# Attention and two expert layers in one kernel: order of clears, scatters and first loads at the entries into the experts

**Profile.** How to read it: one execution, slowest core, us unless ns; L and a number is a source line. 1 busy time by engine, 2 the same in 40 slices (tenths; PEclk the granted TensorE clock), 3 DMA queues, 4 the chain that set the end, 5 groups by cost and what they waited for, 6 DMA issues and landing times.

```text
span 1138.1 us, 22000 instructions
## 1 busy us (share of the span) xinstructions
PE 1093.4 (96%) x7757; PEld 916.7 (81%) x7757; DVE 740.7 (65%) x1706; ACT 531.8 (47%) x945; POOL 452.8 (40%) x339
## 2 busy tenths in 40 slices
PE   7999999999999999999779999999699999999996
PEld 6777777777777777777578999999589999999995
DVE  7767767887778777785436777676445655555641
ACT  3566655555655555564124444444143434353420
POOL 0768877677877788677600000000000000001000
PEclk8999999999999999999899999999799999999998
DMA  5272225223322233211649014447384281241100
GB/s 130 66 229 74 63 74 147 74 69 92 102 64 73 74 94 93 76 33 39 220 159 366 28 37 177 170 173 273 134 322 132 111 317 54 58 156 37 46 10 15
DMA packets 74397, 132.59 MB, mean 117 GB/s; under 512 B 11040, under 2 KB 29472, under 8 KB 74320
## 3 DMA queue, kind: packets, MB, share of 16 engines
q10 hardware_dynamic: 26240, 69.22, 16.8%
q1 hardware_dynamic: 43424, 50.58, 16.6%
q0 software_dynamic: 4656, 11.79, 3.0%
HBM read 106.12 MB, written 19.24 MB: 110 GB/s over the span
## 4 chain that ended last, share of the span: by engine, by line
PE 86%; DVE 5%; issue 2%; DMA 2%; POOL 2%; ACTq 1%; ACT 1%; SPq 0%; DVEq 0%; POOLq 0%
PE PS L734 20%; PE PS L587 13%; PE PS L556 9%; PE PS L504 8%; PE PS L566 7%; PE PS L571 7%; PE PS L751 6%; PE PS L747 6%; PE PS L748 6%; DVE W2L L1142 2%; PE PS L622 1%; PE PS L600 1%; PE PS L766 1%; POOL arena_a L446 1%; DMA moe<-xs 1%
## 5 line engine op out<-in xcount | busy, mean ns | idle before, releaser
L446 POOL TENSOR_TENSOR arena_a<-arena_a,arena_p 128x576 f32<-128x576 f32 x224 | 332.9, 1486 | 86.6 <-ACT arena_p L850 63.8
L1037 DVE TENSOR_REDUCE mx<-PS 128x1 f32<-128x384 f32 (+1 forms) x480 | 246.8, 551 | 110.6 <-PE PS L556 106.7
L734 PE MATMUL PS<-moe,W 128*128 128x128 f32 x2432 | 281.3, 277 | 1.6 <-ACT moe L936 1.6
L734 PEld LDWEIGHTS PS<-moe,W 128*128 128x128 f32 x2432 | 278.4, 193 | 4.0 <-ACT moe L936 2.2
L850 ACT ACTIVATE arena_p<-PS 128x576 f32<-128x576 f32 x288 | 187.7, 653 | 135.7 <-PE PS L571 135.1
L566 PE MATMUL PS<-QHT,KA 128*128 128x288 f32 x576 | 187.1, 329 | 0.0
L556 PE MATMUL PS<-KA,QHT 128*128 128x384 f32 (+1 forms) x480 | 176.1, 368 | 1.8 <-DVE mx L1037 1.8
L571 PE MATMUL PS<-QLT,KB 65*128 65x288 f32 x576 | 171.3, 301 | 0.3 <-ACT QLT L861 0.3
L822 ACT CAST W2H<-W2R 128x1024 fp32r<-128x1024 f32 x148 | 144.3, 1048 | 52.7 <-PE PS L751 39.7
L1142 DVE TENSOR_TENSOR W2L<-W2R,W2H 128x1024 fp32r<-128x1024 f32 x144 | 166.5, 1219 | 1.4 <-ACT W2H L822 1.4
L587 PE MATMUL PS<-arena_p,arena_a 128*64 128x288 f32 x1152 | 160.5, 414 | 0.0
(11 more groups left out here) (174 smaller groups left out, 1138.8 us busy)
## 6 DMA issues: line engine op xcount, KB each, us to landing
W<-in_moe_w ACTq DMA_DIRECT2D x16, 2048.0 KB, 15.0
W2R<-in_moe_w ACTq DMA_DIRECT2D x16, 2048.0 KB, 9.8
moe<-xs SPq DMA_DIRECT2D x40, 258.0 KB, 2.7
arena_a<-in_k SPq DMA_DIRECT2D x32, 288.0 KB, 2.9
arena_a<-in_v SPq DMA_DIRECT2D x32, 288.0 KB, 2.8
KB<-KA SPq DMA_DIRECT2D x32, 288.0 KB, 3.1
arena_a<-in_q SPq DMA_DIRECT2D x32, 256.0 KB, 3.2
xs<-padrow SPq DMA_DIRECT2D x8, 258.0 KB, 3.3
```

The costliest lines, as they stand in the source:

```text
L446: nc.gpsimd.tensor_tensor(Acc[u], Acc[u], P[u][:, t, :], ALU.add).then_inc(acc_step, 1)
L734: last = nc.tensor.matmul(PS[:, HB + f // 4, (f % 4) * PN:(f % 4 + 1) * PN], W1[s][:, d, f * PN:(f + 1) * PN], xT[:, d, :], start=(d == 0) ...
L1037: vec.reduce_max(mx3[0:n, t, c:c + 1], PS[0:n, MXB + b % 2, 0:KB_], AX.X).then_inc(pr_max, 1)
```

**Old kernel.**

| what | value |
|---|---|
| time, median of 3 runs (lowest to highest) | 1141.26 us (1138.81 to 1142.6) |
| the profiled execution: time, span of its trace | 1139.82 us, 1138.1 us |
| busy share of the span: TensorE, VectorE, ScalarE, GpSimd | 96%, 65%, 47%, 40% |
| granted TensorE clock, mean | 0.981 |
| entry into layer 0, 562 to 572 us: TensorE busy, clock | 7.01 of 10 us, 0.84 |
| 572 to 590 us | 15.24 of 18 us, 0.92 |
| 600 to 630 us | 28.57 of 30 us, 1.00 |
| 630 to 700 us | 70.00 of 70 us, 1.00 |
| entry into layer 1, 815 to 832 us | 11.13 of 17 us, 0.70 |

**Task.**

```python
def _attn_ref(q, k, v):                      # q, k, v: 4 x 8 x 1152 x 64
    q_pool = q.reshape(B, H, S // 2, 2, D).mean(axis=3)
    scores = scale * np.matmul(q_pool, k.transpose(0, 1, 3, 2))
    attn = softmax(scores)                   # over 1152 keys
    return np.matmul(attn, v)                # then to x: 2304 x 512

def _moe_ref(x, w_skip, w_gate, w1, w2):     # 8 experts, 512 -> 1024 -> 512
    do_compute = x @ w_skip > 0
    e_idx = np.argmax(x @ w_gate, axis=1)    # one expert for a row
    gate_w = softmax(x @ w_gate)[e_idx]
    y = gate_w * (np.maximum(x @ w1[e_idx], 0) @ w2[e_idx])
    return x + y where do_compute, else x

def _moe2_ref(x, w_gate, w_output_gate, w1, w2):
    eom = 1 / (1 + np.exp(-(x @ w_output_gate)))
    return gate_w * eom[e_idx] * (np.maximum(x @ w1[e_idx], 0) @ w2[e_idx])
```

**Modification.**

- The last head's last two exponential tiles are not added on GpSimd; TensorE sums them along with `Acc` in `sums`.
- The last batch's positions are worked out ahead of its counts (`last_positions`), and GpSimd counts up `handed` after each of its scatters.
- Layer 0: two regions are cleared ahead of the wait for the scatters, six behind the first load is issued or on ScalarE's queue; tile 1 is loaded after those of regions 0 and 1 alone, between the clears. Layer 1: SyncE clears regions 0, 6 and 7, ScalarE 1 to 5, all ahead of the first load.
- The first tile of a layer is transposed from the ring, not from `xa` (`trans_first`).
- Two of the four pieces of the W2 split stand ahead of the copy of the next tile to `xa`, two behind it.
- The transposes of `keep_busy` at both entries are placed anew.

```diff
--- before.py
+++ after.py
@@ -251,6 +251,7 @@
         HEAD_NORM = 5
         ACCS = KT - 1
         EVEN = (KT - 1) // 2
+        DIRECT = [0] * (NH - 1) + [2]
 
         def wait(eng, s, val):
 
@@ -313,13 +314,15 @@
         t_chain = sem("t_chain")
         cnt_mm = sem("cnt_mm")
         ob_free = sem("ob_free")
-        sent = sem("sent")
+        sent, handed = sem("sent"), sem("handed")
         def pad_regions(eng, m, experts):
 
             eng.wait_ge(counts[m], 1)
             for e in experts:
                 c = eng.value_load(cnt_i[m][0:1, e:e + 1], min_val=0, max_val=N)
-                eng.dma_start(xs[ds(c + (m * E + e) * RS, PN), :], padrow[:, :]).then_inc(pads[m] if e else pad_first[m], 16)
+                eng.dma_start(xs[ds(c + (m * E + e) * RS, PN), :],
+                              padrow[:, :]).then_inc(pad_first[m] if e < FIRST_PADS[m] else pads[m], 16)
+        FIRST_PADS = (2, 1)
         NTC = 10
         WCH = 4
         SPLIT_IN = [3, 4, 5, 6]
@@ -382,27 +385,32 @@
                     load_v(h + 1)
 
             for m in range(2):
-                pad_regions(sp, m, range(1))
+                pad_regions(sp, m, range(2) if m == 0 else (0, *range(E // 2 + 2, E)))
                 sp.wait_ge(tables[m], 1)
                 tiles = sp.value_load(tend_i[m][0:1, E - 1:E], min_val=E, max_val=MAXT)
                 first = sp.value_load(row_i[m][0:1, 0:1], min_val=0, max_val=NR * RS - PN)
+
+                def load_x(i, slot):
+                    row = sp.value_load(row_i[m][0:1, ds(i, 1)], min_val=0, max_val=NR * RS - PN)
+                    sp.dma_start(xring[:, ds(slot * ROW, ROW)], xs[ds(row, PN), :]).then_inc(x_in[m], 16)
+
                 if m == 0:
                     for u in range(2):
                         sp.wait_ge(rt_scat[u], 16 * TB * (B // 2))
                 else:
                     sp.wait_ge(ob_free, 1)
-                sp.wait_ge(pad_first[m], 16)
+                sp.wait_ge(pad_first[m], 16 * FIRST_PADS[m])
                 sp.dma_start(xring[:, 0:ROW], xs[ds(first, PN), :]).then_inc(x_in[m], 16)
-                pad_regions(sp, m, range(E // 2 + 1, E))
-
-                def load_x(i, slot):
-                    row = sp.value_load(row_i[m][0:1, ds(i, 1)], min_val=0, max_val=NR * RS - PN)
-                    sp.dma_start(xring[:, ds(slot * ROW, ROW)], xs[ds(row, PN), :]).then_inc(x_in[m], 16)
-
-                sp.wait_ge(pads[m], 16 * (E - 1))
-                for n in range(1, XR):
+                if m == 0:
+                    pad_regions(sp, m, range(4, 6))
+                    sp.wait_ge(x_in[m], 16)
+                    load_x(1, 1)
+                    pad_regions(sp, m, range(6, E))
+                sp.wait_ge(pads[m], 16 * (E - FIRST_PADS[m]))
+                for n in range(2 if m == 0 else 1, XR):
                     sp.wait_ge(x_in[m], 16 * n)
                     load_x(n, n)
+                sp.wait_ge(xt_done[m], 1)
                 with sp.Fori(0, tiles - (XR - 1)) as i:
                     slot = sp.value_load(ring_i[0:1, ds(i, 1)], min_val=0, max_val=XR - 1)
                     sp.wait_ge(xa_done[m], i + 1)
@@ -436,7 +444,7 @@
                 if not has(g):
                     return
                 u = g % 2
-                for t in range(1, KT):
+                for t in range(1, KT - DIRECT[g]):
                     pool.wait_ge(exp_done, KT * g + t + 1)
                     if t == 1:
                         wait(pool, sum_done, g - 1)
@@ -468,7 +476,9 @@
                     first_w2_low(SPLIT_IN.index(h))
                 if h in SCATTER_IN:
                     scatter_rows(*SCATTER_IN[h])
-            scatter_rows(B - 1)
+            for t in range(TB):
+                scatter_rows(B - 1, [t])
+                pool.sem_inc(handed, 1)
 
 
             def scatter_tile(i):
@@ -592,13 +602,16 @@
 
             def sums(g):
 
-                pe.wait_ge(acc_step, ACCS * (g + 1))
+                pe.wait_ge(acc_step, ACCS * (g + 1) - DIRECT[g])
                 if has(g + 3):
                     pe.wait_ge(qht_out, 2 * (g + 3) + 2)
                 wait(pe, norm, HEAD_NORM * (g - 1) + 4)
-                for r in range(SG):
-                    last = nc.tensor.matmul(PS[32 * r:32 * r + 32, TR, 0:SW], ones[:, 0:32],
-                                            Acc[g % 2][:, r * SW:(r + 1) * SW], start=True, stop=True)
+                parts = [Acc[g % 2], *(P[g % 2][:, t, :] for t in range(KT - DIRECT[g], KT))]
+                for n, part in enumerate(parts):
+                    for r in range(SG):
+                        last = nc.tensor.matmul(PS[32 * r:32 * r + 32, TR, 0:SW], ones[:, 0:32],
+                                                part[:, r * SW:(r + 1) * SW],
+                                                start=(n == 0), stop=(n == len(parts) - 1))
                 last.then_inc(sum_done, 1)
 
             def back_values(g):
@@ -714,7 +727,10 @@
             pe.wait_ge(wr_in, 32)
             pe.wait_ge(rt_acc, B)
             nc.tensor.matmul(PS[0:1, 5, 0:NR], onesb[:, 0:1], Raccb[:, :], start=True, stop=True).then_inc(cnt_mm, 1)
-            keep_busy(50, TR)
+            keep_busy(28, TR)
+            for t in range(TB):
+                pe.wait_ge(handed, t + 1)
+                keep_busy(9, TR)
             for u in range(2):
                 pe.wait_ge(rt_scat[u], 16 * TB * (B // 2))
             keep_busy(24, TR)
@@ -724,6 +740,13 @@
                 pe.wait_ge(xa_done[m], i + 1)
                 for d in range(DC):
                     last = transpose(PS[:, XTB, d * PN:(d + 1) * PN], xa[:, d * PN:(d + 1) * PN])
+                last.then_inc(xt_done[m], 1)
+
+            def trans_first(m):
+
+                pe.wait_ge(x_in[m], 16)
+                for d in range(DC):
+                    last = transpose(PS[:, XTB, d * PN:(d + 1) * PN], xring[:, d * PN:(d + 1) * PN])
                 last.then_inc(xt_done[m], 1)
 
             def up(m, i, s):
@@ -774,7 +797,7 @@
 
             for m in range(2):
                 pe.wait_ge(tables[m], 1)
-                trans_x(m, 0)
+                trans_first(m)
                 start = 0
                 for e in range(E):
                     w = m * E + e
@@ -802,9 +825,11 @@
                     keep_busy(8, TR)
                     pe.wait_ge(rt_acc, start + (B + 1))
                     nc.tensor.matmul(PS[0:1, LB, 0:NR], onesb[:, 0:1], Raccb[:, :], start=True, stop=True).then_inc(cnt_mm, 1)
-                    keep_busy(20, TR)
-                    pe.wait_ge(x_in[1], 16)
-                    keep_busy(4, TR)
+                    keep_busy(30, TR)
+                    pe.wait_ge(tables[1], 1)
+                    keep_busy(12, TR)
+                    pe.wait_ge(ob_free, 1)
+                    keep_busy(30, TR)
 
 
         @block.scalar
@@ -930,7 +955,7 @@
                 if m == 0:
                     for u in range(2):
                         act.wait_ge(rt_scat[u], 16 * TB * (B // 2))
-                pad_regions(act, m, range(1, E // 2 + 1))
+                pad_regions(act, m, range(2, 4) if m == 0 else range(1, E // 2 + 2))
                 act.wait_ge(tables[m], 1)
                 act.wait_ge(xt_done[m], 1)
                 nc.scalar.copy(xT, PS[:, XTB, 0:DM].rearrange("p (c n) -> p c n", c=DC)).then_inc(xt_out[m], 1)
@@ -1133,10 +1158,10 @@
                 if ins is not None:
                     ins.then_inc(rt_chain, 1)
 
-            def w2_low(m, w, before):
+            def w2_low(m, w, before, chunks):
 
                 s = w % W2S
-                for c in range(WCH):
+                for c in chunks:
                     f = slice(c * WF, (c + 1) * WF)
                     dve.wait_ge(w_hi[m], before + (c + 1))
                     ins = vec.tensor_tensor(W2L[s][:, f, :], W2R[s][:, f, :], W2H[s][:, f, :].bitcast(f32),
@@ -1177,16 +1202,27 @@
                 body(h)
 
 
-            for done, n in enumerate([*range(8), *range(11, 17), 8, 9, 10, 17]):
+            for done, n in enumerate([*range(8), *range(11, 17), 8]):
                 route_step(B - 1, n, done)
-
-            steps = [B * RT_CHAIN]
+            steps = [(B - 1) * RT_CHAIN + 15]
 
             def then_wait(ins):
 
                 steps[0] += 1
                 ins.then_inc(rt_chain, 1)
                 dve.wait_ge(rt_chain, steps[0])
+
+            def last_positions():
+
+                T = slice((B - 1) * TB, B * TB)
+                Rf = R[:, T].rearrange("p t a e -> p t (a e)")
+                dve.wait_ge(rt_chain, steps[0])
+                then_wait(vec.tensor_tensor(Rf, Rf, Rb[:, T].rearrange("p t a e -> p t (a e)"), ALU.mult))
+                then_wait(vec.tensor_reduce(posf[:, T], Rf, AX.X, ALU.add))
+                vec.tensor_copy(posu[:, T], posf[:, T]).then_inc(rt_rows, 1)
+                then_wait(vec.tensor_tensor(Racc[0:OP, :], Racc[0:OP, :], Rsum[:, :], ALU.add))
+                vec.tensor_copy(Raccb[:, :], Racc[:, :]).then_inc(rt_acc, 1)
```

(7 more changed lines are left out.)

**Predicted.** Both expert-stage entries were taken as bound by a serial chain of transfers and small operations while TensorE idles or runs filler. First entry 3.5 us, second 5 us; 8 of 8.5 us taken: 1133.2 us, from 1129.5 to 1138.

**After the run.** Faster: a run takes 0.61% less time than it did.

| kernel | median us (lowest to highest), runs | ratio to the kernel before, 95% interval |
|---|---|---|
| before | 1140.81 (1138.81 to 1142.6), 4 | |
| changed | 1133.54 (1133.39 to 1136.18), 4 | 0.9939, 0.992 to 0.9958 |

What follows compares the result with a forecast made beforehand.

Steps and rivals of the forecast that it cites:

- The second entry: Start of the second layer's expert stage: fillers, transposes, first product and the wait behind it together win 5 us.
- product and wait as separate terms: Second entry: filler through the wait gives 2.3 us on the product; the 1.54 us wait before L751 goes as well.
- the wait to go: Second entry: the 1.54 us wait before L751 goes, as tile 1 loads ahead of the weights and the split starts without it.
- The second layer's first product: Second entry: 1.1 us of fillers behind the load and 0.6 us on transposes won; early clears may delay the load 0.5 us.
- The first entry: Start of the first layer's expert stage: sums, positions, fillers, transposes from the ring and a removed wait together win 3.5 us.
- the product would start 1.7 us earlier: First entry: first product starts some 1.1 us before 577.62, beside 0.6 us won on the sums.
- the fillers: First entry: at full clock, kept up by filler between scatters, the 24 filler transposes end before the first load lands.
- the sums on TensorE: First entry: the sums wait 1.13 us for GpSimd's last addition; with two rows summed on TensorE some 0.6 us goes.
- The wait of 1.8 us in the first layer's first tile: The 1.79 us wait before L751 goes: tile 1 no longer waits for all clears, nor half the W2 split for tile 1.
- Later waits: Behind the entries, weight issues on ScalarE's queue and VectorE at the third tile may take back part; 8 of 8.5 us taken.

Runs made afterwards that it cites:

- first profile: Profiled execution of the changed kernel from its first timing against the kernel before; slowest of its four runs, 1136.18 us.
- second profile: Profile of the changed kernel timed once more, all edits in, against the kernel before: 1134.23 us, ratio 0.9936.
- whole change: All edits of the change together, timed again against the kernel before as the measure for the parts: 1134.23 us, ratio 0.9936.
- The second entry's part alone: Kernel before with only the second layer's edits (clears, fillers, first tile's transposes from the ring, split order): 1137.51 us, ratio 0.9961.
- other repairs: Changed kernel with W1 loaded early, fewer first-entry fillers, last head's sums on GpSimd, 23 second-entry fillers held until the load's issue: 1131.62 us, ratio 0.9913.

**Why the prediction was right, and where its terms were off.**

The kernel went from 1140.81 to 1133.54 us, 7.3 us less; 1133.2 was forecast. The main cause is the second layer's entry: 3.5 us in the first profile of the changed kernel and 4.8 in the second, against 2.0 to 2.3 from the first layer. Two things act together at the second entry. VectorE splits half of W2 before it waits for the second tile, so TensorE no longer waits 1.54 us for `hTl`, the low part of the hidden values (0.36 in the first profile). And TensorE's clock stays at its upper level, 2.4 GHz (granted clock 1.00 instead of 0.70 between 815 and 832 us), so that the first 64 matmuls take 7.41 instead of 9.69 us. The layer's first tile fell by this from 17.29 to 14.14 us (13.20 in the second profile).

The split order is the condition for the rest. With the split put back behind the copy and the new fillers kept, the kernel took 1138.65 us and nothing was left of the second entry's gain (334.5 us from the first layer's last transposes to the end, 334.1 before), though the clock was as high as in the whole change. The layer's first tile then took 17.97 us instead of 14.14, with its product at 7.41 us and the load of the second tile equally late in both. With the old fillers and the new split order it took 1137.96, and 2.1 us of that gain were left. With both it took 1134.23. The second entry's part alone measured 1137.51 against 1142.05, 4.5 us.

- The second entry was put at 5 us. Right in size: 3.5 us in the first profile, 4.8 in the second, 4.5 by the kernel's time with this part alone. The mechanism was incomplete. The prediction added product and wait as separate terms (2.3 and 1.5 us), but both stand beside the second tile's load: with the split behind the copy the product took 7.41 us and TensorE then waited 2.63 us for `hTl`. Together the two terms gave 3.15 us in the first profile and 4.09 in the second.
- The prediction took the wait to go because the second tile is loaded ahead of the weights. In the first profile it was loaded 0.7 us behind them, landed 6.9 us later and cost 0.9 us; in the second it went 0.1 us ahead and cost nothing.
- The second layer's first product was to start 1.2 us earlier: 1.7 us won on fillers and transposes, less up to 0.5 for clears that delay the first load. It started only 0.3 us earlier after the first layer's last transposes (18.55 against 18.82 us), and 0.7 in the second profile. From the tables to the issue of the first load it takes 2.3 us (817.59 less 815.28), 0.5 more than before, as allowed for; but the tables were 0.2 us later and the load itself took 3.3 instead of 3.0 us.
- The first entry was put at 3.5 us. It gave 2.0 to 2.3, and not where it was expected. The step that failed is that the product would start 1.7 us earlier. It started 1.15 us later in the profile, counted from a mark in the attention stage.
- First reason: the fillers. The prediction took them to end before the load lands, and did not count them: 28, six times 9, and 24 are 106, the first of them at half clock (granted 0.50 between 564 and 568 us), and they ran for 14.5 us in a wait of 12.3 us. They ran until 2.2 us after the landing. With 86 fillers the transposes waited for the load and the product started 1.0 us earlier.
- Second reason: the sums on TensorE, put at +0.6 us. They cost 0.7 us instead, as the copy of the sums started 2.44 us after the weighted values and 1.71 before; with GpSimd adding all nine tiles again it was 1.73. With fewer fillers as well, the product then started 0.7 us earlier than with fewer fillers alone (47.49 against 48.16 us after the mark). The kernel's time did not resolve this (1134.78 against 1134.23).
- The wait of 1.8 us in the first layer's first tile went, as forecast (16.67 to 14.60 us), but of the two causes named either is enough: with the second tile loaded late the tile still took 14.62 us, with the split behind the copy 14.61.
- Missed: the new split order is in every tile, not only at the entries. Three tiles that took 15.05 us take 14.6, 1.4 us together. That made good what the fillers and the sums lost, so the total came out right partly by luck.
- Later waits were expected to take back half a microsecond. Right in size: the first layer's second tile grew from 16.21 to 16.73 us (16.83 in the second profile). Of that, 0.2 to 0.3 us is the copy of the next tile, which now stands behind split pieces that wait for ScalarE: with the split behind the copy the tile took 16.55. Most of its excess over 14.6 was there before. ScalarE is held 4.51 us by the issue of a third 2 MB load in a row (4.33 before). With the first of the three issued before the loop that last issue took 0.61 us, the tile took 14.58, and the kernel 1131.71 us: the best simple version. With other repairs on top it was 1131.62, the same.

Open: why 18 records of sums take 2.42 us; what decides whether the second entry's clock holds when the load lands late; and how far the early clears there, the positions ahead of the counts and the transposes from the ring count, as none of them was run alone.

**What to carry to other kernels.**

Count fillers against the length of the wait, slow ones included, and let them end just before what they wait for; a filler that is still queued when the data lands stands in front of real work. When a clock or a wait is improved at a stage's start, look for what runs beside it (here load, copy, split): the gain only comes if that chain is shortened too. When a small load that is needed soon and large loads that are needed later go out on two queues at about the same time, fix their order with a semaphore; here it was left open, a few tenths of a microsecond decided it, and the small load took at least 1.3 us longer when it went second. That fix itself was not run. Where an engine both computes and issues large transfers, move one of three issues in a row to an earlier quiet place.

**What the runs showed of the hardware.**

- In the kernel before, a 128x128 filler took 0.28 us (1.11 for 4) after TensorE had idled 6.43 us, at a granted clock of 0.50; in the changed one it took 0.115 us (4.81 for 42) when TensorE had been kept busy, at 1.00. These are the two levels, 1.2 and 2.4 GHz. The Trainium skill, "TensorE: Matmul & The Clock Gate", Part 1: The HAM clock gate, says that "the default state is throttled, and activity releases the throttle"; the trace agrees, with a granted clock of 0.70 against 1.00 in the same 17 us.
- The clock is not held by fillers for sure. Of eleven profiles with the new fillers at the second entry, seven have a first product of 7.41 us and four one of 9.04. Idle times between the last filler and the landed tile were 0.18 to 1.16 us in the seven, and 0.96, 1.28, 2.16 and 2.27 us in the four, so 0.96 and 1.16 stand on either side.
- A wait of 2 us inside a layer can cost the clock too: 0.57 granted over the 8 us behind a wait of 1.99 us (the second entry's part alone, first layer), but 1.00 behind one of 1.79 us in the kernel before.
- A tile's load of 258 KB that SyncE issued 0.6 to 0.9 us behind the first of ScalarE's 2 MB loads landed 6.9 to 7.3 us after its issue (six profiles of the change and its variants). Issued 0.1 to 0.5 us ahead (four profiles), it was there when VectorE came for it 5.2 to 5.6 us after the issue.
- The third 2 MB load in a row on one queue held the issuing engine 4.51 us, where the first two took 0.40 us each. With one of the three issued 14 us earlier, the last one took 0.61 us.
